# A mixture-of-experts kernel: the second product's tokens split into two column halves of the TensorE array

## The chip, the cores and the metric

The kernel runs on one core of a Trainium2 chip, in one launch. The metric is the device time of that launch in microseconds, lower is better. Everything is fp32.

## The reference

Attention with a window and a few global columns (4 batches, 8 heads, 768 positions, head dimension 64), and behind it two layers of experts on N = 3072 tokens of D = 512. Each layer picks one of E = 8 experts for a token and applies two products with F = 1024 between them:

```python
def _moe_ref(x, w_gate, w_output_gate, w1, w2):
    logits = x @ w_gate
    e_idx = np.argmax(logits, axis=1)
    ...
    for e in range(E):
        mask = e_idx == e
        h = np.maximum(x[mask] @ w1[e], 0.0)
        ye = h @ w2[e]
        out[mask] = gate_w[mask, None] * eom[mask, e, None] * ye
```

The second layer (`_moe2_ref`) routes by cosine similarity with `expert_emb` and has the same two products, `gate_w * (relu(x @ w1[e]) @ w2[e])`.

## The kernel before

The kernel runs in stages on the one core. Attention comes first: for each batch and each group of 128 positions, steps of two heads. In a step TensorE computes the two heads' scores (L1139); the head dimension is 64, so head 0's operands lie in partitions 0 to 63 and head 1's in 64 to 127, and each of the two matmuls uses 64 of the 128 rows of the array and writes a PSUM bank of its own. VectorE reduces them (L862), ScalarE takes the exponential (L693), TensorE turns the probabilities (L1084) and multiplies them by v (L1155 and L1157).

Then, for each of the two layers, `route` (VectorE, with some matmuls at L1174 to L1185) sorts the tokens by expert. Each expert's tokens are padded to whole tiles of P = 128 tokens; how many tiles an expert has is read from a table at run time, so that each expert is a loop over its tiles (L1223). TensorE's body for one tile i:

- `first_product` (L1196): for each of 8 blocks of 128 hidden units, 4 matmuls over the pieces of D (KC = 4), with a 128x128 block of w1 as the stationary operand and the turned x of the tile, `x_gt`, as the moving one of 128 columns. The result, hidden units by tokens, fills four banks, two blocks each.
- `x_tr(i + 1)` (L1191): waits for the gathered x of the next tile and turns it into bank 5 with four transposes (L1084).
- `second_product` (L1208): y = h w2. For each of FC = 8 pieces c of the hidden units the stationary operand is `h_t[:, c, :]`, 128 hidden units by 128 tokens, and the moving one 512 columns of w2. All 8 add up in bank 4, tokens in the partitions. Ahead of every second c stands a wait for ScalarE's relu of that piece (`L.h`), and the last matmul increments `L.mm2`.

ScalarE's relu (L745) copies each first-product bank into `h_t`; VectorE copies the turned x (L1022) and scales y out of bank 4 into `y_sb` (L1033), once L.mm2 has come. In layer one VectorE then computes the next layer's logits from `y_sb` (L1041) and ScalarE stores it; in layer two GpSimd scatters it to the output. GpSimd gathers each tile's x ahead of time. The weights of an expert, 2 MB for each product, are loaded by SyncE's queue into two sets of buffers, so that the next expert's come in while the present one runs. Engines are synchronised by semaphores written out by hand; the order of the instructions in the source is the order in which each engine gets them. The call names no place in the array; without one, the place and size follow from the operands' partitions and sizes, so that the score matmuls are row halves and all others that are named here use the whole array.

Of the kernel before, what the change touches and what calls it, by code (L numbers as in the profile page):

```python
# [21 lines left out]
P = 128  # L22
# [18 lines left out]
def attention_moe_moe(nc, q, k, v, n_global, n_local, w_gate, w_output_gate, w1a, w2a, expert_emb, tau,  # L41
                      w1b, w2b, out):
    B, H, S, D = q.shape
    DM = H * D
# [8 lines left out]
    FC = FF // P  # L53
# [9 lines left out]
    with ExitStack() as ctx:  # L63
        def sb(name, shape, dt=F32):
            return ctx.enter_context(nc.sbuf_tensor(name, shape, dt))
# [4 lines left out]
        banks = [ctx.enter_context(nc.psum_tensor(f"bank{n}", [P, 512], F32)) for n in range(8)]  # L70
# [86 lines left out]
        w2_sb = sb("w2_sb", [P, 2 * FC * DM])  # L157
        x_g = sb("x_g", [P, DM])
        x_gt = sb("x_gt", [P, KC, P])
        h_t = sb("h_t", [P, FC, P])  # L160
# [915 lines left out]
        def _(pe):  # L1076
            credit(pe, "pe")
            T = nc.tensor
            pe.wait_ge(s_const, 6)

            def transposes(bank, src):

                for c in range(4):
                    t_ = T.transpose(bank[:, c * P:(c + 1) * P], src[:, c * P:(c + 1) * P], ident[:, :])  # L1084
                return t_
# [84 lines left out]
            for n, L in enumerate(layers):  # L1170
                cols = NT if n == 0 else COLS

                pe.wait_ge(L.counted, 1)
                T.matmul(banks[0][:, 0:cols * E], before[:, :], r_oh[:, 0:cols, :].rearrange("p t e -> p (t e)"),  # L1174
                         start=True, stop=False)
                T.matmul(banks[0][:, 0:cols * E], ones[:, :], r_cmp[:, 0:cols, :].rearrange("p t e -> p (t e)"),
                         start=False, stop=True)
                T.matmul(banks[1][:, 0:E], ones[:, :], r_cum[:, cols - 1, :], start=True, stop=True)\
                    .then_inc(L.ranks, 1)
                nv = 2 + n  # L1180
                for t in range(cols):
                    if t % CHUNK == 0:
                        pe.wait_ge(L.onehot, t // CHUNK + 1)
                    buf, at = slot_lo[t // LO_SPLIT], t % LO_SPLIT
                    m_ = T.matmul(banks[2][:, 0:nv * COLS], buf[:, at * P:(at + 1) * P],  # L1185
                                  slot_hi[:, t, 0:nv, :].rearrange("p m g -> p (m g)"),
                                  start=(t == 0), stop=(t == cols - 1))
                m_.then_inc(L.perm_ps, 1)
                L.credit(pe, "pe")
                pe.wait_ge(L.table, 1)  # L1190
                def x_tr(i):  # L1191
                    pe.wait_ge(L.x_ld, 16 * i + 16)
                    pe.wait_ge(L.xt, i + FIRST)
                    transposes(banks[5], x_g[:, :]).then_inc(L.t1, 1)

                def first_product(i, w1):  # L1196

                    pe.wait_ge(L.xt, i + (1 + FIRST))
                    for k in range(PIECES):
                        for f in range(FPP):  # L1200
                            at = (k * FPP + f) * P
                            for c in range(KC):
                                m_ = T.matmul(banks[k][:, f * P:(f + 1) * P],  # L1203
                                              w1_sb[:, w1 + c * FF + at:w1 + c * FF + at + P], x_gt[:, c, :],
                                              start=(c == 0), stop=(c == KC - 1))
                        m_.then_inc(L.mm1, 1)

                def second_product(i, w2):  # L1208
                    pe.wait_ge(L.y, i + FIRST)
                    for c in range(FC):  # L1210
                        if c % FPP == 0:
                            pe.wait_ge(L.h, PIECES * i + (c // FPP + 1 + FIRST))
                        m_ = T.matmul(banks[4][:, :], h_t[:, c, :], w2_sb[:, w2 + c * DM:w2 + (c + 1) * DM],  # L1213
                                      start=(c == 0), stop=(c == FC - 1))
                    m_.then_inc(L.mm2, 1)

                x_tr(0)
                start = 0
                for e in range(E):
                    end = pe.value_load(tab[0:1, n, e:e + 1], min_val=e + 1, max_val=TILES)  # L1220
                    pe.wait_ge(w1_ld[n][e % 2], 16 * (e // 2 + 1) + FIRST * (e % 2))
                    pe.wait_ge(w2_ld[n][e % 2], 16 * (e // 2 + 1) + FIRST * (e % 2))
                    with pe.Fori(start, end) as i:  # L1223
                        first_product(i, e % 2 * KC * FF)
                        x_tr(i + 1)
                        second_product(i, e % 2 * FC * DM)
                    start = end
# [26 lines left out]
```

## Time and profile before

| | us |
|---|---|
| median of 2 runs | 1201.67 |
| lowest, highest | 1198.12, 1205.23 |
| the profiled execution | 1197.2 |
| its span, first to last instruction | 1195.3 |
| its mean granted TensorE clock | 0.963 of full speed |

The profile is of one execution. PE stands for TensorE's matmuls, PEld for its weight loads, DVE for VectorE, ACT for ScalarE, POOL for GpSimd. The page gives busy times by engine, the chain of work that ended last, and groups of instructions by source line; the trace can be asked for the timeline, for the busy time in given windows, and for the waits. Ends of matmuls are modelled, starts are recorded.

### The profile page before, as it was taken

How to read it: one execution, taken by the hardware profiler on the slowest of the kernel's cores; microseconds unless marked ns; L12 is line 12 of the kernel's file. 1: busy time of each engine (PE TensorE's matmuls, PEld its weight loads, DVE VectorE, ACT ScalarE, POOL GpSimd, SP SyncE). 2: the span in 40 equal slices, each digit the busy share in tenths (PEclk: the TensorE clock that was granted, in tenths of full speed). 3: DMA queues.
4: the chain of work that ended last, by engine and by line, in shares of the span. 5: the costliest groups of instructions: out<-in, count | busy, mean ns of one | idle time of the engine just before them, and what ended most of it. 6: DMA issues, size and time to landing. Idle time of an engine off the chain costs nothing.

```text
span 1195.3 us, 20670 instructions
## 1 busy us (share of the span) xinstructions
PE 1114.9 (93%) x6936; PEld 845.3 (71%) x6936; DVE 444.4 (37%) x1517; ACT 270.0 (23%) x790; POOL 158.4 (13%) x436
## 2 busy tenths in 40 slices
PE   6999999994799999999999995499999999999995
PEld 4888788884577777777777773477777777777773
DVE  6566555666144444444444446601100000010000
ACT  4556655552011111111111111011111111111110
POOL 1000000000111111111111110012222222222221
PEclk9999999995799999999999998699999999999998
DMA  9954455802015154241414235012425144140110
GB/s 172 191 129 111 118 128 132 325 27 81 27 35 184 36 175 135 76 162 50 174 53 164 77 137 184 9 35 105 174 102 175 44 171 149 59 168 30 35 40 15
DMA packets 142004, 131.34 MB, mean 110 GB/s; under 512 B 104783, under 2 KB 104783, under 8 KB 141840
## 3 DMA queue, kind: packets, MB, share of 16 engines
q1 hardware_dynamic: 125600, 92.29, 26.3%
q0 software_dynamic: 6960, 21.77, 5.4%
q10 hardware_dynamic: 9408, 16.81, 3.8%
q8 instruction: 22, 0.36, 0.1%
q14 instruction: 14, 0.11, 0.0%
HBM read 109.87 MB, written 22.02 MB: 110 GB/s over the span
## 4 chain that ended last, share of the span: by engine, by line
PE 90%; DVE 5%; issue 3%; DMA 1%; POOL 0%; POOLq 0%; DVEq 0%; ACT 0%; SPq 0%; ACTq 0%
PE bank L1203 34%; PE bank L1213 32%; PE bank L1084 8%; PE bank L1139 4%; PE bank L1155 4%; PE bank L1157 3%; PE bank L1185 2%; PE bank L1101 2%; DVE x_tok L839 0%; DMA n_words<-in_n_local_dram 0%; DMA x_g<-x_rows,gidx 0%; DMA x_g<-y_rows,gidx 0%; DVE nbias L808 0%; DVE neg_s L862 0%; DVE v_win L1041 0%
## 5 line engine op out<-in xcount | busy, mean ns | idle before, releaser
L1203 PEld LDWEIGHTS bank<-x_gt,w_sb 128*128 128x128 f32 x3648 | 420.1, 193 | 28.7 <-issue 26.3
L1203 PE MATMUL bank<-x_gt,w_sb 128*128 128x128 f32 x3648 | 420.7, 277 | 1.6 <-DVE x_gt L1022 1.6
L1213 PE MATMUL bank<-w_sb,h_t 128*128 128x512 f32 x912 | 400.8, 592 | 0.0
L1213 PEld LDWEIGHTS bank<-w_sb,h_t 128*128 128x128 f32 x912 | 168.8, 190 | 190.8 <-issue 190.8
L745 ACT ACTIVATE h_t<-bank 128x256 f32<-128x256 f32 x228 | 86.9, 381 | 525.2 <-PE bank L1203 525.2
L1033 DVE TENSOR_SCALAR y_sb<-bank,scale_c 128x512 f32<-128x512 f32 x57 | 42.8, 751 | 359.6 <-PE bank L1213 359.6
L562 POOL TENSOR_TENSOR pad_p<-zeros 128x1 f32<-128x1 f32 x196 | 37.0, 189 | 872.6 <-PE bank L1084 471.8
L1022 DVE COPY x_gt<-bank 128x512 f32<-128x512 f32 x59 | 40.8, 692 | 247.8 <-PE bank L1084 247.8
L693 ACT ACTIVATE probs<-neg_s,neg_m 128x256 f32<-128x256 f32 x192 | 96.0, 501 | 103.2 <-DVE neg_m L862 103.2
L1041 DVE CUSTOM_DVE_ANT_0 v_win<-y_sb,nbias 128x512 f32<-128x512 f32 x174 | 108.8, 688 | 1.2
L862 DVE CUSTOM_DVE_ANT_0 neg_s<-bank,nbias 128x256 f32<-128x256 f32 x192 | 73.4, 420 | 60.7 <-issue 58.9
L1155 PE MATMUL bank<-v_win,probs_t 128*128 128x64 f32 x384 | 76.4, 281 | 0.0
L1155 PEld LDWEIGHTS bank<-v_win,probs_t 128*128 128x128 f32 x384 | 57.8, 190 | 23.4 <-issue 23.4
L1157 PE MATMUL bank<-v_own,probs_t 128*128 128x64 f32 x384 | 74.2, 275 | 0.0
L753 ACT ACTIVATE y_sq<-y_sb 128x512 f32<-128x512 f32 x29 | 18.3, 630 | 246.6 <-DVE y_sb L1033 246.6
L1139 PE MATMUL bank<-k_t,q_t 64*128 64x256 f32 x384 | 69.4, 439 | 2.2 <-issue 2.2
L1084 PE MATMUL bank<-ident,probs 128*128 128x128 f32 x384 | 59.4, 278 | 0.4 <-ACT probs L693 0.4
L1157 PEld LDWEIGHTS bank<-v_own,probs_t 128*128 128x128 f32 x384 | 58.3, 192 | 0.0
L1084 PE MATMUL bank<-ident,x_g 128*128 128x128 f32 x236 | 36.4, 278 | 14.8 <-DMA x_g<-y_rows,gidx 7.5
L1084 PEld LDWEIGHTS bank<-ident,probs 128*128 128x128 f32 x384 | 46.3, 157 | 1.8 <-ACT probs L693 1.1
L852 DVE COPY probs_t<-bank 128x512 f32<-128x512 f32 x48 | 33.2, 692 | 29.0 <-PE bank L1084 29.0
L1139 PEld LDWEIGHTS bank<-k_t,q_t 64*128 64x128 f32 x384 | 29.7, 190 | 15.9 <-issue 15.3
(163 smaller groups left out, 641.0 us busy)
## 6 DMA issues: line engine op xcount, KB each, us to landing
w_sb<-in_moe_w_dram SPq DMA_DIRECT2D x32, 2048.0 KB, 9.4
y_rows<-y_sb ACTq DMA_DIRECT2D x29, 256.0 KB, 2.0
q_in<-in_q_dram SPq DMA_DIRECT2D x24, 256.0 KB, 4.8
k_in<-in_k_dram SPq DMA_DIRECT2D x24, 256.0 KB, 5.5
v_own<-in_v_dram SPq DMA_DIRECT2D x24, 256.0 KB, 3.1
x_rows<-x_tok ACTq DMA_DIRECT2D x24, 256.0 KB, 4.2
v_win<-in_v_dram SPq DMA_DIRECT2D x24, 192.0 KB, 4.2
nbias<-in_moe_expert_emb_dram ACTq DMA_DIRECT2D x1, 2048.0 KB, 8.1
```

What stands on the lines that cost most here:

```text
L693: e_ = nc.scalar.activation(probs[:, s % 2, i, :], neg_s[:, s % 2, i, :], ACT.Exp, bias=neg_m[:, i, s % STEPS:s % STEPS + 1], scale=-1.0, ...
L745: nc.scalar.activation(h_t[:, k * FPP:(k + 1) * FPP, :].rearrange("p c t -> p (c t)"), banks[k][:, 0:FPP * P], ACT.Relu).then_inc(L.h, 1)
L862: t_ = V.tensor_tensor_reduce(neg_s[:, s % 2, i, :], score_bank(s, i)[:, 0:WIN], nbias[:, c, 2 * a + i, :], 1.0, 3e38, ALU.add, ALU.min, n ...
L1022: V.tensor_copy(x_gt[:, :, :].rearrange("p c t -> p (c t)"), banks[5][:, :]).then_inc(L.xt, 1)
L1033: V.tensor_scalar(y_sb[:, :], banks[4][:, :], scale_c[:, n, bass.ds(i, 1)], None, ALU.mult).then_inc(L.y, 1)
L1041: t_ = V.tensor_tensor_reduce(dot_out[e], y_sb[:, :], emb[:, e * DM:(e + 1) * DM], 1.0, 0.0, ALU.mult, ALU.add, dot[:, e:e + 1])
L1084: t_ = T.transpose(bank[:, c * P:(c + 1) * P], src[:, c * P:(c + 1) * P], ident[:, :])
L1139: m_ = T.matmul(score_bank(s, i)[:, 0:WIN], q_t[rows, j % 2, a, :], k_t[rows, j % 2, a, :], start=True, stop=True)
L1155: T.matmul(acc, probs_t[:, t % 2, i, 0, :], v_win[:, tj % TPB, h * D:(h + 1) * D], start=True, stop=False)
L1157: m_ = T.matmul(acc, probs_t[:, t % 2, i, 1, :], v_own[:, tj % TPB, h * D:(h + 1) * D], start=False, stop=True)
L1203: m_ = T.matmul(banks[k][:, f * P:(f + 1) * P], w1_sb[:, w1 + c * FF + at:w1 + c * FF + at + P], x_gt[:, c, :], start=(c == 0), stop=(c == ...
L1213: m_ = T.matmul(banks[4][:, :], h_t[:, c, :], w2_sb[:, w2 + c * DM:w2 + (c + 1) * DM], start=(c == 0), stop=(c == FC - 1))
```

## The change

In `second_product` each matmul of all 128 tokens becomes two, one for each 64 tokens (D is the head dimension, 64, here used as a number). The stationary operand of each is `h_t[:, c, g:g + 64]`, the moving one is the same 512 columns of w2 for both, the output is partitions g to g + 63 of bank 4, and `tile_position=(0, g)` puts the matmul on columns g to g + 63 of the array. `m_` is now the matmul of the second half, so L.mm2 is incremented by the last of them. Waits, buffers and all other engines are as before.

```diff
                     for c in range(FC):
                         if c % FPP == 0:
                             pe.wait_ge(L.h, PIECES * i + (c // FPP + 1 + FIRST))
-                        m_ = T.matmul(banks[4][:, :], h_t[:, c, :], w2_sb[:, w2 + c * DM:w2 + (c + 1) * DM],
-                                      start=(c == 0), stop=(c == FC - 1))
+                        for g in range(0, P, D):
+                            m_ = T.matmul(banks[4][g:g + D, :], h_t[:, c, g:g + D],
+                                          w2_sb[:, w2 + c * DM:w2 + (c + 1) * DM],
+                                          start=(c == 0), stop=(c == FC - 1), tile_position=(0, g))
                     m_.then_inc(L.mm2, 1)
```

## Rows read from the trace of the kernel before

**Rows 1.** The page: span; busy us (share of the span) and instructions by engine.
```profile
span 1195.3 us, 20670 instructions
PE 1114.9 (93%) x6936; PEld 845.3 (71%) x6936; DVE 444.4 (37%) x1517; ACT 270.0 (23%) x790; POOL 158.4 (13%) x436
```

**Rows 2.** The page: the chain that ended last, by engine and by line.
```profile
PE 90%; DVE 5%; issue 3%; DMA 1%; POOL 0%; POOLq 0%; DVEq 0%; ACT 0%; SPq 0%; ACTq 0%
PE bank L1203 34%; PE bank L1213 32%; PE bank L1084 8%; PE bank L1139 4%; PE bank L1155 4%; PE bank L1157 3%; PE bank L1185 2%; PE bank L1101 2%; DVE x_tok L839 0%; DMA n_words<-in_n_local_dram 0%; DMA x_g<-x_rows,gidx 0%; DMA x_g<-y_rows,gidx 0%; DVE nbias L808 0%; DVE neg_s L862 0%; DVE v_win L1041 0%
```

**Rows 3.** Windows of time: length, busy us by engine, granted clock, DMA.
```profile
core 0: us, PE busy (x) PEld busy (x) DVE busy (x) ACT busy (x) POOL busy (x), PEclk, DMA share, GB/s
318.00:725.00 407.00, 407.00 (x2376) 299.87 (x2376) 188.32 (x588) 60.43 (x169) 43.12 (x112) 1.00 0.31 108
780.00:1195.30 415.30, 402.88 (x2337) 295.40 (x2335) 40.41 (x56) 42.91 (x112) 84.93 (x220) 0.99 0.26 93
...
602.80:609.40 6.60, 6.60 (x62) 6.60 (x61) 6.04 (x20) 1.76 (x5) 0.00 (x0) 1.00 0.10 40
```

**Rows 4.** Timeline of PE over one expert tile: start us, length us, what.
```profile
602.35 7.31 PE L1203 MATMUL bank<-x_gt,w_sb 128*128 128x128 f32 x64
609.50 0.60 PE L1084 MATMUL bank<-ident,x_g 128*128 128x128 f32 x4
609.93 7.03 PE L1213 MATMUL bank<-w_sb,h_t 128*128 128x512 f32 x16
616.80 4.40 PE L1203 MATMUL bank<-x_gt,w_sb 128*128 128x128 f32 x38
```

**Rows 5.** Groups by line: busy us, mean ns of one, idle before.
```profile
L1213 PE MATMUL bank<-w_sb,h_t 128*128 128x512 f32 x912 | 400.8, 592 | 0.0
L1213 PEld LDWEIGHTS bank<-w_sb,h_t 128*128 128x128 f32 x912 | 168.8, 190 | 190.8 <-issue 190.8
```

**Rows 6.** Timeline: weight loads in the same second product, first and last ones.
```profile
610.37 0.19 PEld L1213 LDWEIGHTS bank<-w_sb,h_t 128*128 128x128 f32 x1 [0.24 <-issue]
610.80 0.19 PEld L1213 LDWEIGHTS bank<-w_sb,h_t 128*128 128x128 f32 x1 [0.24 <-issue]
...
616.38 0.19 PEld L1203 LDWEIGHTS bank<-x_gt,w_sb 128*128 128x128 f32 x1 [0.24 <-issue]
```

**Rows 7.** L1139 in the windows 204.72:204.74, 205.03:205.05 and 205.05:205.07, in turn.
```profile
L1139 PE MATMUL bank<-k_t,q_t x2: 480/480/480, 204.7 to 204.7; 64*128 64x256 f32 x2
...
L1139 PE MATMUL bank<-k_t,q_t x3: 376/480/480, 204.7 to 205.0; 64*128 64x256 f32 x3
...
L1139 PE MATMUL bank<-k_t,q_t x4: 376/428/480, 204.7 to 205.1; 64*128 64x256 f32 x4
```

**Rows 8.** Timeline: the same burst and the reader of its scores.
```profile
204.73 0.70 PE L1139 MATMUL bank<-k_t,q_t 64*128 64x256 f32 x4
...
205.49 0.42 DVE L862 CUSTOM_DVE_ANT_0 neg_s<-bank,nbias 128x256 f32<-128x256 f32 x1 [0.76 <-issue]
```

**Rows 9.** Timeline of PE and of PEld around another score burst.
```profile
209.29 0.60 PE L1084 MATMUL bank<-ident,k_in 128*128 128x128 f32 x4
209.82 0.70 PE L1139 MATMUL bank<-k_t,q_t 64*128 64x256 f32 x4
210.46 0.43 PE L1155 MATMUL bank<-v_win,probs_t 128*128 128x64 f32 x2
...
209.82 0.30 PEld L1139 LDWEIGHTS bank<-k_t,q_t 64*128 64x128 f32 x4 [0.17 <-issue]
210.46 0.30 PEld L1155 LDWEIGHTS bank<-v_win,probs_t 128*128 128x128 f32 x2 [0.33 <-issue]
```

**Rows 10.** Who waited for whom: us in total, times, longest.
```profile
ACT h_t L745 <- PE bank L1203: 525.2, 200, 36.1
...
DVE y_sb L1033 <- PE bank L1213: 359.6, 57, 6.4
```

## The prediction

> **What bounds the kernel now.** I read the page's shares first. TensorE is busy 93% of the 1195.3 us span and every other engine is at 37% or under [rows 1]. The chain that ended last gives PE 90%, of which the experts' first product (L1203) has 34% and the second (L1213) 32% [rows 2]. The chain says that a microsecond added to the second product is a microsecond added to the end, as long as no stall elsewhere can take it up. So I asked next for stalls. In the window from 318 to 725 us, the first layer's experts, PE is busy 407.00 of 407.00 us at a granted clock of 1.00, and in 780 to 1195.3 it is busy all but the last 12 us, when only the last tile's scaling and scatter are left [rows 3]. There is no idle time of PE in which added work could hide. The time up to 318 us and the routing between the layers hold no L1213 and stay as they are.
>
> Then one tile of 128 tokens in the timeline of PE [rows 4]. The first product starts at 602.35, the turning of the next tile's x (L1084) at 609.50, the second product at 609.93 and the next first product at 616.80. So a tile costs 7.15 + 0.43 + 6.87 = 14.45 us, with nothing between the parts. A fp32 matmul of the source is two matmul records: 57 tiles of 8 calls are the 912 records of L1213 [rows 5], so 16 records take 6.87 us, 0.429 us each for 512 columns. The group's block lasts 7.03 us by its modelled end, 0.16 us more than the distance to the next start; this 0.16 us is the tail of the last record and overlaps what follows. I take it off each block's end below to get the end of its stream.
>
> The weight loads cost nothing now: the load for the next record starts in the middle of the present one (one each 0.43 us, 0.19 us long), and the next first product's load (616.38) is pulled ahead of its matmul (616.80) too [rows 6]. The loads' share of PEld is thus no term of the sum; the streams are.
>
> **The change, part by part.** It removes 16 records of 512 columns on the whole array from each tile and adds 32 of the same 512 columns on half of the array's columns. Nothing else moves: the waits on L.h stand ahead of the same c, the one increment of L.mm2 stays on the last matmul, no DMA and no other queue is passed.
>
> *Streams.* A record's time goes by its moving columns (0.429 us for 512, 7.15 / 64 = 0.112 us for 128 [rows 4]), and these stay 512 each. So half the array per record saves nothing: everything hangs on whether the two halves stream at the same time. If they do, 32 records take 16 slots of 0.429 us, 6.87 us as before. If they don't, 32 x 0.429 = 13.74 us. The trace of before has no column halves, but it has row halves: L1139, the scores of two heads, each on 64 of the 128 rows, 4 records a burst. In the window 204.72 to 204.74 two of its matmuls are already running, each given 480 ns; a third shows in 205.03 to 205.05 and the fourth in 205.05 to 205.07 [rows 7]. The whole burst lasts 0.70 us from 204.73 [rows 8]. Four streams of 256 columns one after the other would need 4 x 0.215 + 0.16 = 1.02 us and a first load besides. That this is not only the modelled end is shown by VectorE: it starts to reduce these scores at 205.49, 0.76 us after the burst's first matmul [rows 8]. So this PE does run two tiles of the array at once, at full speed for each: 2 x 0.215 + 0.16 = 0.59 us, and 0.11 us for the first load. Bounds for the added streams: 0 (as the row halves) and 6.87 us a tile (no overlap at all). I take 0, because the nearest row is the same engine, the same fp32 pairs and the same half array; what differs is that the row halves read different partitions and write different banks, while the column halves read all 128 partitions twice at once and write two halves of one bank. This difference is what keeps the other end alive.
>
> *Changing the array's form.* Now PE goes from whole-array matmuls to half-array ones and back, twice a tile. In attention this is seen at each L1139. On the way in: the block of L1084 at 209.29 ends its stream at 209.29 + 0.60 - 0.16 = 209.73; the load of L1139 isn't pulled ahead but starts at 209.82, and counted back from the burst's end (210.52 - 0.16 - 2 x 0.215) its first stream starts at 209.93. A gap of 0.20 us, of which 0.09 is waiting and 0.11 the exposed load. On the way out: the stream ends at 210.36 and the next load (L1155) starts only at 210.46, 0.10 us, and then that load of 128 columns is exposed, 0.11 us by the same measure: 0.21 us [rows 9]. In the changed kernel the way in loads 64 columns for each half; if a load goes by its columns that is 0.055 us in place of 0.11. So a tile gains 0.15 + 0.21 = 0.36 us; the bounds are 0.19 (loads hidden, the waits alone) and 0.41 us (as in attention). I take 0.36: 57 x 0.36 = 20.5 us, bounds 11 and 23. The second of a pair trails the first by some 10 to 20 ns (the third and fourth record above, in neighbouring windows of 20 ns) [rows 7], 0.5 to 1 us over 57 tiles, of which I count 0.5. If each slot lost such 10 ns, it would be 57 x 16 x 0.01 = 9 us more; I keep that for the upper end.
>
> *Issue and loads.* A second product becomes 64 instructions (32 loads, 32 matmuls) in place of 32. The first product issues 128 in 7.15 us [rows 4], 0.056 us each; the new second product needs one per 0.107 us. No cost. Two loads of 64 columns per slot of 0.429 us are together what one load of 128 is now, and that one ends with 0.24 us to spare in each slot [rows 6]. No cost while they are pulled ahead; if that cover goes, see the second rival.
>
> *What is late next.* L.mm2 comes 0.4 us later: VectorE's scaling waited 359.6 us in 57 waits for it and ScalarE's relu 525.2 us for L1203 [rows 10], so both only wait longer. In 602.80 to 609.40 VectorE is busy 6.04 of 6.60 us in layer one, but PE doesn't wait for it [rows 3]. Longer tiles give all of them, and the weight DMAs, more room.
>
> **The sum.** The profiled execution took 1197.2 us (span 1195.3 and 1.9 around it); 1197.2 + 20.5 + 0.5 = 1218.2, so 1218 us, +1.75%. The two runs of before have the median 1201.67, 4.5 above it; against that the same 21 us would read 1223.
>
> **The rivals.**
>
> *One after the other* (the change doesn't do what a half array is for). For: both halves read the same partitions, which no row here shows. Against: two tiles of the array at once in [rows 7, 8]. Price: 57 x 6.87 = 392 us, with the changes of form 1197.2 + 392 + 21 = 1610 us, 34% slower. It decides as soon as even 5% of the overlap is missing (0.4 us a tile is another 2%).
>
> *Loads not hidden.* The loads of a half wait for the other half's matmul. A pair of loads would add 0.055 to 0.11 us to each of the 16 slots: 57 x 16 x that = 50 to 100 us, 1268 to 1318 us. For: in the row halves the second pair's loads are ahead, but these go to other rows. Against: on the whole array the next load runs under the present matmul on the very same rows [rows 6], and the 0.70 us of [rows 8] leave no room for a load between the pairs. The Trainium skill, "TensorE: Matmul & The Clock Gate", Part 3 (The mechanism), says that a load overlaps a matmul in flight only where the row group differs, which column halves never have; by that rule the loads would be exposed and the time that of this rival, and [rows 6] don't agree with it as it stands. The same section measured three column tiles at 2.38 times one; by its 0.79 for each tile an estimate of the product would be 32 x 0.429 / 1.59 = 8.66 us, and the time about 1320.
>
> *Strict order.* Program order is half 0's two records, then half 1's two. If a matmul never overtakes, half 0's second record must wait for its first, and one slot is lost at each product's ends: 17 slots, 57 x 0.429 = 24.5 us more, 1243 us. Against: four row records with strict order would need three slots, 3 x 0.215 + 0.16 + 0.11 = 0.92 us, not 0.70 [rows 8]. The same page (What overlaps and what doesn't) has matmuls start and end in program order; by it the time would be this 1243.
>
> *Faster.* Only if a half-array record streamed faster than 0.84 ns a column. In [rows 7, 8] the pairs are 0.31 us apart (204.73 to about 205.04), less 0.11 for the load 0.20, which is 256 columns at the same rate. Almost excluded; 2% would need a product of 6.4 us.
>
> **How the numbers follow.** Clean overlap 0.60, at 1218 with an own range of 1208 (loads hidden) to 1230 (10 ns a slot). Strict order 0.08 at 1243. Loads exposed or partial overlap 0.12 at 1268 to 1318. One after the other 0.18 at 1589 to 1610. Faster 0.02. The range leaves out the last two, 0.20: 1208 to 1320. About 2% (24 us) is what a measurement of this kernel tells from no change. My forecast lies 3 us under that line; of the clean case I put two thirds below it, 0.40, the rest above. Slower: 0.20 + 0.08 + 0.12 + 0.18 = 0.58; faster 0.02; within 2% 0.40. So slower is the likelier class, though the likeliest single time is just inside.
>
> **What the profile after would show.** Right: L1213 with 1824 (or by its inner line number) matmul records of 512 columns on 64-column loads; a block of 32 that lasts 7.0 to 7.1 us; a start about 0.15 us after L1084's stream end and the next L1203 about 0.2 us after its own; a tile period of 14.8 us instead of 14.45; PE's share of the chain unchanged. Wrong: a block near 13.9 us (no overlap), near 8 to 9 us (loads or partial overlap), or of 7.5 us (one slot more); a gap at the change of form far from 0.2 us; a granted clock under 1.00 in the expert stage.

## The result and the profile after

| us | before | changed |
|---|---|---|
| median of the 2 runs of each | 1201.67 | 1215.95 |
| the profiled execution | 1197.2 | 1216.3 |
| its span | 1195.3 | 1214.3 |
| its mean granted clock | 0.963 | 0.964 |

The ratio of these runs is 1.0149, with an interval of 1.0081 to 1.0217. Repeated later in 5 rounds on one chip the medians were 1196.43 and 1216.54, ratio 1.0168, interval 1.0109 to 1.0228. So the change costs some 1.7%. That it costs something is clear of the interval; whether it is more or less than 2% is not, though the points lie under it. The spans of the two profiled executions differ by 19.0 us. Single runs of that series took 1195.18 to 1212.08 us with the kernel before and 1216.05 to 1231.57 with the changed one. The kernels of the experiments were run once each, so they are read from the tile's period in the timeline, and their total times only go with it.

The chain of the changed kernel has the same shape as in [rows 2], with L1214 in the place of L1213 and the same share of 32%. The page's chain by line and its groups (busy us, mean ns of one, idle before):

```profile
PE bank L1203 34%; PE bank L1214 32%; PE bank L1084 8%; PE bank L1139 4%; PE bank L1155 4%; PE bank L1157 3%; PE bank L1185 2%; PE bank L1101 2%; DVE x_tok L839 0%; DMA n_words<-in_n_local_dram 0%; DMA x_g<-x_rows,gidx 0%; DMA x_g<-y_rows,gidx 0%; DVE nbias L808 0%; DVE neg_s L862 0%; DVE v_win L1041 0%
...
L1214 PE MATMUL bank<-w_sb,h_t 128*64 128x512 f32 x1824 | 404.0, 595 | 0.0
L1214 PEld LDWEIGHTS bank<-w_sb,h_t 128*64 128x64 f32 x1824 | 125.8, 137 | 237.5 <-issue 237.5
```

Twice the records of [rows 5], each of the same 592 ns or a little more, and together they are busy 404.0 us in place of 400.8. The mean times the count is 1085 us, so on average 2.7 records are open at once where before it was 1.3: two of them run side by side. One tile in the timeline of PE of the changed kernel (start us, length us), and under it the weight loads of the same second product:

```profile
616.01 0.60 PE L1084 MATMUL bank<-ident,x_g 128*128 128x128 f32 x4
616.54 7.09 PE L1214 MATMUL bank<-w_sb,h_t 128*64 128x512 f32 x32
623.56 7.41 PE L1203 MATMUL bank<-x_gt,w_sb 128*128 128x128 f32 x64
630.81 0.60 PE L1084 MATMUL bank<-ident,x_g 128*128 128x128 f32 x4
...
616.54 0.20 PEld L1214 LDWEIGHTS bank<-w_sb,h_t 128*64 128x64 f32 x4 [0.17 <-issue]
617.03 0.14 PEld L1214 LDWEIGHTS bank<-w_sb,h_t 128*64 128x64 f32 x2 [0.29 <-issue]
617.46 0.14 PEld L1214 LDWEIGHTS bank<-w_sb,h_t 128*64 128x64 f32 x2 [0.28 <-issue]
...
622.61 0.14 PEld L1214 LDWEIGHTS bank<-w_sb,h_t 128*64 128x64 f32 x2 [0.28 <-issue]
623.56 2.53 PEld L1203 LDWEIGHTS bank<-x_gt,w_sb 128*128 128x128 f32 x22 [0.81 <-issue]
```

Against [rows 4], start to start: the transposes take 0.53 us instead of 0.43, the second product 7.02 instead of 6.87, the first product 7.25 instead of 7.15. That is 0.10 + 0.15 + 0.10 = 0.35 us a tile, 14.80 in place of 14.45, and 57 x 0.35 = 20 us. The loads tell what the 0.35 is. Two of 64 columns come each 0.43 us, under the running matmuls, as one did in [rows 6] (they start with the recorded start of the running record, not in its middle, as the prediction had it; the next record's load is done one slot ahead either way). But at the two ends they are no longer ahead: the first ones start together with their matmul at 616.54, and the first product's load starts at 623.56 with its matmul, where before it was 0.42 us early (616.38 against 616.80). The first load is open (no matmul runs over it), and ahead of it PE stands still for 0.10 us. It looks as if PE waits for the array to run empty; the trace shows the length of the wait and where it comes, not what it waits for. The open load can be seen in the records: the first two of a block (616.54) are given 643 ns, the next ones 592, which makes the mean of 595.

Busy time by windows of the changed kernel (length, busy us by engine, granted clock, DMA), to be held against [rows 3]:

```profile
0.00:318.00 318.00, 279.84 (x2120) 230.28 (x2121) 183.44 (x768) 163.62 (x503) 27.31 (x97) 0.94 0.54 135
318.00:733.00 415.00, 415.00 (x2809) 275.63 (x2808) 187.68 (x585) 60.32 (x169) 43.15 (x112) 1.00 0.31 106
```

PE has no idle time in the first layer's experts and a granted clock of 1.00 here too, and nothing changed before 318 us. "Busy" hides the loss: the modelled end of a record reaches over the 0.10 us of waiting, so the new waits don't show as idle time of PE. They have to be read from the starts.

### The profile page after: what moved, and what is told of

Same layout as the page of the kernel before. It is cut to its first block, busy times and chain, and to the rows that moved or that the text cites. A ratio compares the mean times of both kernels' runs of the same rounds, so it can differ in the third digit from the quotient of the medians.

```text
span 1214.3 us, 22494 instructions
## 1 busy us (share of the span) xinstructions
PE 1133.6 (93%) x7848; PEld 799.2 (66%) x7848; DVE 444.3 (37%) x1517; ACT 270.1 (22%) x790; POOL 158.4 (13%) x436
## 4 chain that ended last, share of the span: by engine, by line
PE 90%; DVE 5%; issue 3%; DMA 1%; POOL 0%; POOLq 0%; DVEq 0%; ACT 0%; SPq 0%; ACTq 0%
PE bank L1203 34%; PE bank L1214 32%; PE bank L1084 8%; PE bank L1139 4%; PE bank L1155 4%; PE bank L1157 3%; PE bank L1185 2%; PE bank L1101 2%; DVE x_tok L839 0%; DMA n_words<-in_n_local_dram 0%; DMA x_g<-x_rows,gidx 0%; DMA x_g<-y_rows,gidx 0%; DVE nbias L808 0%; DVE neg_s L862 0%; DVE v_win L1041 0%
## 5 line engine op out<-in xcount | busy, mean ns | idle before, releaser
L1203 PEld LDWEIGHTS bank<-x_gt,w_sb 128*128 128x128 f32 x3648 | 415.2, 193 | 47.0 <-issue 44.6
L1203 PE MATMUL bank<-x_gt,w_sb 128*128 128x128 f32 x3648 | 426.1, 278 | 1.6 <-DVE x_gt L1022 1.6
L1214 PE MATMUL bank<-w_sb,h_t 128*64 128x512 f32 x1824 | 404.0, 595 | 0.0
L1214 PEld LDWEIGHTS bank<-w_sb,h_t 128*64 128x64 f32 x1824 | 125.8, 137 | 237.5 <-issue 237.5
L1139 PE MATMUL bank<-k_t,q_t 64*128 64x256 f32 x384 | 69.1, 437 | 2.1 <-issue 2.1
L1139 PEld LDWEIGHTS bank<-k_t,q_t 64*128 64x128 f32 x384 | 29.6, 189 | 15.8 <-issue 15.2
```

Source lines behind the costliest of these rows:

```text
L1139: m_ = T.matmul(score_bank(s, i)[:, 0:WIN], q_t[rows, j % 2, a, :], k_t[rows, j % 2, a, :], start=True, stop=True)
L1203: m_ = T.matmul(banks[k][:, f * P:(f + 1) * P], w1_sb[:, w1 + c * FF + at:w1 + c * FF + at + P], x_gt[:, c, :], start=(c == 0), stop=(c == ...
L1214: m_ = T.matmul(banks[4][g:g + D, :], h_t[:, c, g:g + D], w2_sb[:, w2 + c * DM:w2 + (c + 1) * DM], start=(c == 0), stop=(c == FC - 1), til ...
```

## The experiments

The theory after the result: the two halves stream at once and fully, and the loss is the price of changing the array's form, whole to halves and back, once each per tile: 0.10 us of waiting and 0.05 us for an open load of 64 columns on the way in, 0.10 and 0.10 us on the way out. Its rivals: the halves disturb each other by some 0.02 us in each of the 16 slots (a slot is the 0.429 us in which a record of 512 columns streams); or a half-array record streams in half the time and the halves take turns.

**The changed kernel again**, for the size. No edit.

> The changed kernel once more, in 5 rounds, for a narrower ratio. Form theory (two halves stream at once; a tile loses 0.35 us to two changes of the array's form): 57 x 0.35 = 20 us over the kernel before, ratio 1.0165 +- 0.002. If the 14 to 19 us seen in the medians and spans had been chance between runs, the ratio would be nearer 1.01 or 1.02.

1.0168, 20.1 us between the medians. The loss is no chance between runs.

**Half 1 left out but for c = 0.**

```diff
                         for g in range(0, P, D):
+                            if g and c:
+                                continue
...                          # the stop flag is set for half 1's single c
```

> Half 1 (tokens 64 to 127 of a tile) is computed for c = 0 alone, the rest of its product is left out; half 0 is complete. The number of tiles in layer two may differ, since its routing sees other values: the tile period in the timeline is what is read. Form theory: half 1 is hidden wholly beside half 0, so the block stays at 7.0 us and the period at 14.8 us. Rival (a half-array record streams twice as fast and the halves take turns): the block is about 3.9 us, the period 11.7. Rival (the halves disturb each other in each slot): the block loses most of the 0.15 us that it gained, 6.9 us, period 14.65.

Timeline of PE:

```profile
601.14 7.08 PE L1216 MATMUL bank<-w_sb,h_t 128*64 128x512 f32 x18
608.15 7.41 PE L1203 MATMUL bank<-x_gt,w_sb 128*128 128x128 f32 x64
615.40 0.60 PE L1084 MATMUL bank<-ident,x_g 128*128 128x128 f32 x4
615.93 7.08 PE L1216 MATMUL bank<-w_sb,h_t 128*64 128x512 f32 x18
```

18 records take 7.01 us where 32 took 7.02, and the period is 14.79 us. The 14 missing records were free, and the loss of 0.35 us is there without them: it isn't the halves disturbing each other, and a half-array record isn't faster than a whole one. (The whole kernel took 1200.29 us with one tile less, 56: 3584 records of L1203, 64 a tile. What is left out of layer one's output can change how layer two routes.)

**Both calls on half 0** (half 0's product is added up twice, half 1 has c = 0 alone).

```diff
-                        for g in range(0, P, D):
+                        for n_, g in enumerate((0, D, 0) if c == 0 else (0, 0)):
...                          # start and stop flags are set to match
```

> Both calls of each c go to half 0 (its product is added up twice, half 1 gets c = 0 alone), so nothing but the place in the array differs from the changed kernel. Output is not the reference's; tile counts in layer two may differ. Form theory: records on one half take turns, 32 slots of 0.429 us: block 13.9 us, period 21.7 us, about 1608 us in all if the tiles stay 57. Rival (a half-array record streams twice as fast): block 7.0, period 14.8.

Timeline of PE:

```profile
610.86 13.95 PE L1214 MATMUL bank<-w_sb,h_t 128*64 128x512 f32 x34
624.74 7.41 PE L1203 MATMUL bank<-x_gt,w_sb 128*128 128x128 f32 x64
```

13.88 us: 32 x 0.429 + 0.15. The whole kernel took 1593.22 us with 56 tiles. This is the rival "one after the other" of the prediction made real: the place in the array, `tile_position=(0, g)`, and with it the partitions of the bank that are written, is worth 6.9 us a tile.

**Even c in halves, odd c whole**, and **c = 0 to 3 in halves, 4 to 7 whole.** The two share out the work alike and differ in the number of changes of form, 8 against 2.

```diff
+                        width = D if c % 2 == 0 else P      # or: if c < 4
-                        for g in range(0, P, D):
+                        for g in range(0, P, width):
...                          # g:g + width in the place of g:g + D
```

> Even c in two halves, odd c whole: the work is the same, half of it in halves, but the array changes its form 8 times a tile instead of twice. Form theory (a change into halves costs 0.10 + 0.05 us, out of them 0.10 + 0.10): 14.45 + 4 x 0.35 = 15.85 us a tile, 1197 + 57 x 1.4 = 1277 us. Rival (the halves lose 0.35 / 16 = 0.022 us in each slot and changes are free): half of the loss of the changed kernel, 14.63 us a tile, 1207 us.

> c = 0 to 3 in halves, c = 4 to 7 whole: as much work in halves as in the alternating kernel, with 2 changes of form. Form theory: the same 14.80 us a tile as with all in halves, 1216 us. Rival (loss by the slot): 14.63 us, 1207 us.

Timelines of PE, the alternating kernel first:

```profile
604.47 8.33 PE L1215 MATMUL bank<-w_sb,h_t 128*64 128x512 f32 x24
612.64 7.31 PE L1203 MATMUL bank<-x_gt,w_sb 128*128 128x128 f32 x64
619.78 0.60 PE L1084 MATMUL bank<-ident,x_g 128*128 128x128 f32 x4
620.31 8.33 PE L1215 MATMUL bank<-w_sb,h_t 128*64 128x512 f32 x24
```

```profile
601.38 7.29 PE L1215 MATMUL bank<-w_sb,h_t 128*64 128x512 f32 x24
608.50 7.31 PE L1203 MATMUL bank<-x_gt,w_sb 128*128 128x128 f32 x64
```

15.84 us a tile and 1275.12 us in all with 8 changes; 14.80 us and 1216.08 us with 2 (the next block of the second kernel starts at 616.18). Expected were 15.85 and 1277, 14.80 and 1216. Loss by the slot would have given 1207 for both. Four pairs cost 15.84 - 14.45 = 1.39 us and one costs 0.35: a pair costs 0.35 us whether it stands at the ends of the second product or inside it. In both kernels the last c is whole, so L1203 is back at 7.14 to 7.15 us and the way out is paid inside the second product.

**Row halves in place of column halves** (the second half of the rows writes bank 6, which isn't added: half of the product is left out).

```diff
-  T.matmul(banks[4][g:g + D, :], h_t[:, c, g:g + D], w2_sb[:, ...], ..., tile_position=(0, g))
+  T.matmul(banks[4 + g // 32][:, :], h_t[g:g + D, c, :], w2_sb[g:g + D, ...], ..., tile_position=(g, 0))
```

> The second product in row halves instead of column halves: 64 of the 128 hidden units of each c at a time, into bank 4 and bank 6; bank 6 isn't added, so half of the product is left out of the output (tile counts of layer two may differ; the period is what is read). Form theory: two row halves stream at once as the scores do, and the loads have all 128 columns, so a tile pays 0.20 + 0.21 us: period 14.86 us. If the row form changes were cheaper than the column form's, 14.80 or less.

```profile
603.69 7.14 PE L1214 MATMUL bank<-w_sb,h_t 64*128 64x512 f32 x32
610.76 7.41 PE L1203 MATMUL bank<-x_gt,w_sb 128*128 128x128 f32 x64
```

7.07 us against the column halves' 7.02, period 14.85 (the next block starts at 618.54). The 0.05 us between them is the first load, 128 columns against 64. So the reading of the score bursts in [rows 7 to 9] carried over from rows to columns in each part.

**How far ahead does TensorE take a matmul of the other half?** The source gives half 0's two records, then half 1's two. One kernel gives all 16 of half 0 first:

```diff
-                    for c in range(FC):
-                        for g in range(0, P, D):
+                    for g in range(0, P, D):
+                        for c in range(FC):
...                          # the waits on L.h stand in half 0's loop only
```

> All 8 c of half 0 first (16 records), then all 8 of half 1; same work, same result. It asks how far ahead TensorE looks for a matmul of the other half. If matmuls start strictly in program order: only the last record of half 0 can run beside the first of half 1, 31 slots, block 13.4 us, period 21.2, about 1580 us. If a matmul of the other half is taken past any number of waiting ones: block 7.1 us, 1216 us. In between: the overlap is as deep as the look-ahead, and the block tells it.

Its PE block and the loads of a part of it:

```profile
615.94 12.29 PE L1214 MATMUL bank<-w_sb,h_t 128*64 128x512 f32 x32
628.16 7.41 PE L1203 MATMUL bank<-x_gt,w_sb 128*128 128x128 f32 x64
...
620.72 0.14 PEld L1214 LDWEIGHTS bank<-w_sb,h_t 128*64 128x64 f32 x1 [0.29 <-issue]
621.14 0.19 PEld L1214 LDWEIGHTS bank<-w_sb,h_t 128*64 128x64 f32 x3 [0.29 <-issue]
621.57 0.19 PEld L1214 LDWEIGHTS bank<-w_sb,h_t 128*64 128x64 f32 x2 [0.23 <-issue]
622.00 0.20 PEld L1214 LDWEIGHTS bank<-w_sb,h_t 128*64 128x64 f32 x2 [0.23 <-issue]
622.49 0.14 PEld L1214 LDWEIGHTS bank<-w_sb,h_t 128*64 128x64 f32 x1 [0.29 <-issue]
```

The block takes 12.22 us: 28 slots of 0.429, the 0.15 us of the changed kernel, and 0.06 us for half 1's own open load (622.00 to 622.49 is 0.49, not 0.43); 1527.58 us in all. One load a slot up to 620.72, then more than one: half 1 starts at 621.14, 12 slots after the block's first, while records 13 to 15 of half 0's 0 to 15 still wait. So a matmul does overtake waiting ones of the other half, but only when no more than the last four of half 0 are left, the running one among them. Strict order would have been 31 slots, no limit 16; neither holds.

**Quarters**, 32 tokens and columns each, in the same order (two records each).

```diff
-                        for g in range(0, P, D):
+                        for g in range(0, P, 32):
```

> Four quarters of 32 tokens and 32 columns, 64 records a tile. The halves-outer run showed 28 slots for 32 records: a matmul of another part of the array starts when it is at most 4 records behind the oldest unfinished one. By that, in the order two records of each quarter in turn, three of the four quarters run at a time: 64 / 3 = 22 slots, block 9.5 us, period 17.2 us, about 1355 us. With a look-ahead that reaches everything: 16 slots, period 14.78, 1215 us. In strict order: 33 slots, block 14.3, period 22, 1625 us.

```profile
602.47 7.07 PE L1214 MATMUL bank<-w_sb,h_t 128*32 128x512 f32 x64
609.48 7.41 PE L1203 MATMUL bank<-x_gt,w_sb 128*128 128x128 f32 x64
```

A miss: 64 records in 7.01 us, 16 slots; 1216.91 us, not 1355. All four quarters ran at once, though the fourth's first record is 6 behind. So the limit of four isn't counted over all records. What fits both runs is a count for each part of the array: it holds four records, and the hand-out in program order stops when the next record's part is full. **Blocks of four c** for each half put a number on that:

```diff
-                    for c in range(FC):
-                        for g in range(0, P, D):
+                    for g, cs in ((0, 0), (D, 0), (0, 4), (D, 4)):
+                        for c in range(cs, cs + 4):
...                          # the waits on L.h stand in half 0's blocks only
```

> Second product in halves, in blocks of 4 c: 8 records of half 0, 8 of half 1, and so on. The quarters ran 4 at a time although the fourth was 6 records behind the oldest, so the look-ahead isn't a count over all records. New theory: each part of the array holds 4 records, the running one among them, and the hand-out in program order stops only when the next record's part is full. That gives 28 slots for halves-outer (as seen), 16 for the quarters (as seen), and here 20: half 1 starts when half 0 runs its fifth record. Block 8.7 us, period 16.5 us, 1311 us. If four is not a depth for each part but chance of that run, the block would be elsewhere between 7.1 and 10.5 us.

```profile
603.41 8.97 PE L1214 MATMUL bank<-w_sb,h_t 128*64 128x512 f32 x32
612.31 7.41 PE L1203 MATMUL bank<-x_gt,w_sb 128*128 128x128 f32 x64
...
605.18 0.19 PEld L1214 LDWEIGHTS bank<-w_sb,h_t 128*64 128x64 f32 x3 [0.29 <-issue]
605.61 0.20 PEld L1214 LDWEIGHTS bank<-w_sb,h_t 128*64 128x64 f32 x2 [0.23 <-issue]
606.04 0.20 PEld L1214 LDWEIGHTS bank<-w_sb,h_t 128*64 128x64 f32 x2 [0.23 <-issue]
606.53 0.14 PEld L1214 LDWEIGHTS bank<-w_sb,h_t 128*64 128x64 f32 x1 [0.29 <-issue]
```

8.90 us where 20 slots and the 0.15 would be 8.73; 1322.76 us instead of 1311, in a series in which the kernel before took 1205.35. The start of half 1 is where it was said to be, at 605.18, four slots after the block's first. Each time a half starts anew its first load is open (606.04 to 606.53 is 0.49, not 0.43); three such are the 0.17 us that were missing. So the rule of four for each part was made to fit two orders and foretold a third; how the engine does it, no run shows.

**The first product in column halves as well**, transposes whole, and then **no change of form at all**, with the transposes made by plain matmuls in halves.

```diff
                             for c in range(KC):
+                                for g in range(0, P, D):
-                                m_ = T.matmul(banks[k][:, ...], w1_sb[:, w1 + c * FF + at:... + P], x_gt[:, c, :], ...)
+                                    m_ = T.matmul(banks[k][g:g + D, ...], w1_sb[:, w1 + c * FF + at + g:... + D],
+                                                  x_gt[:, c, :], ..., tile_position=(0, g))
```

```diff
-                    transposes(banks[5], x_g[:, :]).then_inc(L.t1, 1)
+                    for c in range(KC):
+                        for g in range(0, P, D):
+                            m_ = T.matmul(banks[5][g:g + D, c * P:(c + 1) * P], x_g[:, c * P + g:c * P + g + D],
+                                          ident[:, :], start=True, stop=True, tile_position=(0, g))
+                    m_.then_inc(L.t1, 1)
```

> The first product in column halves as well (64 hidden units each), so that only the four transposes of x use the whole array: still 2 changes of form a tile, 128 records of 128 columns in the first product in place of 64. Form theory with no other limit: period 14.80 us or a little less, 1216 us. Rival: TensorE can't take loads and matmuls so fast; the fastest row so far is one instruction each 0.056 us (128 in 7.15 us), and at this pace 256 instructions take 14.3 us, period 21.9, about 1620 us.

> Both products in halves, and the four transposes of x made by plain matmuls with the identity, also in halves (8 slots of 0.107 us in place of 4 records of 0.107): the expert loop never changes the array's form. Form theory: 7.00 (as measured with the first product in halves, less the wait at its end) + 0.87 + 6.87 = 14.73 us a tile, 1213 us, and the loads run ahead with no wait where the parts meet. Rival (the 0.10 us wait belongs to the change from one line to the next in half form, not to the change of form): 14.9 us or more, 1225 us.

Timelines of PE, first product in halves, and no change:

```profile
604.34 7.16 PE L1204 MATMUL bank<-x_gt,w_sb 128*64 128x128 f32 x128
611.43 0.66 PE L1084 MATMUL bank<-ident,x_g 128*128 128x128 f32 x4
612.02 7.09 PE L1216 MATMUL bank<-w_sb,h_t 128*64 128x512 f32 x32
618.93 7.16 PE L1204 MATMUL bank<-x_gt,w_sb 128*64 128x128 f32 x128
```

```profile
600.81 7.03 PE L1220 MATMUL bank<-w_sb,h_t 128*64 128x512 f32 x32
607.68 7.15 PE L1208 MATMUL bank<-x_gt,w_sb 128*64 128x128 f32 x128
614.66 1.04 PE L1196 MATMUL bank<-ident,x_g 128*64 128x128 f32 x16
615.54 7.03 PE L1220 MATMUL bank<-w_sb,h_t 128*64 128x512 f32 x32
```

With both products in halves a tile takes 14.59 us, 1203.82 us in all: less than the changed kernel, and less than expected. The first product itself is faster, about 7.00 us (7.09 with the 0.09 at its end) instead of 7.15: its 64 slots fell from 0.112 to 0.109 us. The same two changes of form stand now around the short transposes, and there the pair costs less: 0.09 us of waiting behind the first product, 0.16 more in the transposes (0.59 against 0.43: 0.10 of waiting at their end, and 0.06 for their open load), 0.04 in the second product (6.91 against 6.87). That is 0.29 us and not 0.35. What stands open on the way out is now the transposes' load, 142 ns in mean, and not L1203's, 193 ns; so a pair's price goes by the first load behind each change.

With no change of form the second product is back at 6.87 us, as before the change; all waits between the parts are gone, 14.73 us a tile and 1213.79 us (the kernel before took 1205.35 in this series). The first product takes 6.98 us. The transposes take 0.88 us in place of 0.43, since a plain matmul is two records for each half: 16 records, two at a time. So the 0.15 us of the second product belong to the form, not to the halves.

**Both products in quarters.** The first product's loop as above with 32 for D, and the second's.

> Both products in quarters of 32 columns, transposes whole. With the first product in halves its slot fell from 0.112 to 0.109 us, at 0.107 the stream is the limit. If loads alone are its limit: 6.87 to 6.95 us for the first product, period 14.45 to 14.55 us, 1197 to 1203 us. If 512 loads and matmuls can't be issued so fast (the fastest so far is one each 0.028 us, 256 in 7.09 us): at this pace 14.2 us for the first product, period 21.7, 1610 us.

Timeline of PE, layer one and layer two:

```profile
606.18 7.17 PE L1204 MATMUL bank<-x_gt,w_sb 128*32 128x128 f32 x256
613.28 0.66 PE L1084 MATMUL bank<-ident,x_g 128*128 128x128 f32 x4
...
894.94 3.66 PE L1204 MATMUL bank<-x_gt,w_sb 128*32 128x128 f32 x124
898.77 3.28 PE L1204 MATMUL bank<-x_gt,w_sb 128*32 128x128 f32 x110 [0.16 <-issue]
903.51 0.86 PE L1204 MATMUL bank<-x_gt,w_sb 128*32 128x128 f32 x22 [1.46 <-issue]
```

A miss on both sides: the pace holds (512 instructions in 7.10 us, 0.014 us each) but the product gets no faster than in halves (7.10 against 7.09 us), so narrower loads gain nothing more; and the kernel takes 1251.00 us, because PE now stops for 0.16 to 3 us at places inside the block, 24 us in 35 stops of L1204, with "issue" as the cause; by the period of 14.57 us alone the kernel would stand near 1204. That idle time is only part of the loss: the layer-two tile from 942.07 to 957.22 shows 0.15 us of it and takes 15.15 us, 0.58 more than 14.57. The page's instruction queue moved 0.85 MB, against 0.36 in the kernel before and 0.56 in the kernel with no change of form, where no such stop shows. A longer loop body that has to be fetched is what these rows suggest; it was not isolated.

None of these beats the kernel before. Halving the first product is worth some 0.16 us a tile (7.15 against 6.98 to 7.00), and a pair of changes of form costs more; a version with all transposes of an expert done together would change the form less often. It was not tried, since it needs room for the turned x of several tiles; by these numbers it could bring some 57 x 0.16 = 9 us, under 1%, and the pairs that are left, one for each of the 16 loops over an expert's tiles, would take 16 x 0.3 = 5 us of it (an estimate).

## Why the prediction was right

- **The streams**, 0 us added: right, 16 slots of 0.429 us. The step from row halves to column halves was the open one; the quarters, the row halves and the half left out show it too. The rival "one after the other" (0.18) is refuted by the kernel that puts both calls on one half: that is what it would look like.
- **Changing the form**, 0.36 us a tile: measured 0.35, in the pieces given (0.15 in, 0.20 out). The load by its columns, an estimate from [rows 9], holds: 0.05 us open for 64, 0.10 for 128. Columns alone don't set it, though: the transposes' open load of 128 columns cost 0.06 us with the first product in halves, which no row of before could show. 20.5 us expected, 20 by the timeline, 19.0 by the spans and 20.1 by the later medians. The 0.5 us for the second of a pair trailing the first can't be told apart from nothing: the second product takes 7.02 us with both halves and 7.01 with one.
- **Issue**: right, no cost. The prediction leaned on 0.056 us an instruction; the first product in halves kept 0.028 (256 in 7.09 us).
- **Loads not hidden** (0.12): it did not happen, two loads come each 0.43 us under the streams. So the rule of the Trainium skill, "TensorE: Matmul & The Clock Gate", Part 3, that a load overlaps only where the row group differs, does not hold for column halves here: all of them use the same rows. Nor did the estimate of 1320 us from its 2.38 for three column tiles come out: two and four parts lost nothing by the slot here. Three were not run.
- **Strict order** (0.08): refuted. The second product in halves needs 16 slots and not 17 (6.87 us with no change of form). So matmuls of different halves don't keep to program order, the rule that the prediction set beside this rival; they do so within the look-ahead above, and the order of the source, two records for each half, is well inside it.
- **How much of it is seen**: 1218 against 1216.3 for the profiled execution and 1215.95 in the median. The expected 1.75% came out as 1.5 to 1.7%. The prediction gave "slower by over 2%" a chance of 0.58, and the point came out under 2%: the likeliest single time was right, the likelier side of 2% was not. With 1.68% and a line at 2%, on which side a run falls is partly luck. Of the 0.38 that the slower rivals had, some was too much by the rows of before (a load under a matmul of the same rows in [rows 6], two slots for four records in [rows 8]); but no row of before had two matmuls on the same rows at once, and that doubt was fair.
- **The profile after**: the block was said to be 7.0 to 7.1 us long, a period of 14.8: 7.09 and 14.80.

## What to carry to other kernels

Splitting a matmul of 512 moving columns over parts of the array costs nothing in streams and gains nothing, as long as the moving columns stay the same. With 128 moving columns it gained a little, 0.112 to 0.109 us a slot, and not enough to pay for the changes of form. Count these changes: each pair cost 0.29 to 0.35 us here, and it doesn't show as idle time. Don't give one part many records in a row: two at a time lost nothing, eight at a time took 20 slots in place of 16, and all sixteen 28.

## What the runs showed of the hardware

- Parts of the array run at once in column halves (2 x 512 columns in 0.429 us), column quarters (4 x) and row halves, in fp32, with no loss by the slot.
- A matmul of one part starts ahead of waiting ones of another part. Four records for each part fit the orders tried: 28 slots for halves-outer, 20 for blocks of four c, 16 for two records each in turn.
- Going from the whole array to parts or back costs 0.10 us of waiting and the first load: 0.05 us for 64 columns, 0.10 for 128, and 0.06 for the 128 of a transpose (first product in halves).
- A first product of 128 moving columns in column halves takes 0.109 us a slot against 0.112 with whole loads; in quarters it gets no faster.
- In the kernel with both products in quarters, whose first product alone is 512 loads and matmuls, PE stopped for 0.16 to 3 us in places, 24 us in all before L1204; why was not isolated.
